# A chunked delta-rule attention kernel: 64x64 blocks of two batches in place of 32x32 blocks, other buffers and another lead-in

### What does this kernel compute?

```python
# 1: attention, B, H, S, D = 4, 8, 768, 48
k_n = k / (norm(k) + 1e-06)
for t in range(S):
    y[:, :, t] = q_t @ state
    v_old = k_t @ state
    state = state + beta_t * outer(k_t, v_t - v_old)
x = y.transpose(0, 2, 1, 3).reshape(3072, 384)
# 2: soft mixture of experts, E, slots = 8, 32 (4 per expert), F = 1024
logits = x @ phi
d = softmax(logits, axis=0); c = softmax(logits, axis=1)
slot_out[e] = relu((d.T @ x)[e] @ w1[e]) @ w2[e]
x = c @ slot_out
# 3: feed forward, d_ff = 2048
h = x @ w_in
out = maximum(0.01 * h, h) @ w_out
```

### What was edited?

- State change, old values and old outputs work on two heads at once: the state is kept as a block-diagonal 128 x 96 matrix for each pair of heads, and VectorE adds only the two diagonal blocks, in two instructions. New values, outputs, scores, grams, cross terms and joins work on 64x64 blocks of two batches; for those GpSimd builds block-diagonal operands per tile (`bridge`, `first_half`, `whole_t`). Each kind of product is 16 calls for a tile, where it was 32.
- The cross terms and joins are made per tile, one step ahead, not in a round per four tiles. Scores and turned queries are made one step ahead, not nine. The turned keys stay in their ring of ten tiles.
- The turned outputs of a tile are made one step later. Tile 0 skips the products with the zero state.
- The block of small loads is gone: ScalarE's queue loads constants and phi, GpSimd's queue beta.
- w2 of the first four experts is loaded in 32 pieces, two per step from step 1; before, two of the four were loaded in the lead-in and the others after the attention stage.
- In the lead-in TensorE makes additional products of zeros (`keep_warm`).
- In the feed-forward stage each output tile has its own signal when its products are done.

```diff
...
+RING_K = LEAD + 3
+RING_Q = 3
+RING_V = 3
...
+    def keep_gram(eng, copy, t):
+        eng.wait_ge(g_full, t + 1)
+        for b in range(B):
+            last = copy(gram[t // GROUP % 2][part(b), :, t % GROUP, :].rearrange("p (h r) c -> p r h c", r=2),
+                        deep[part(b), gram_banks(t), 0:HP * SECOND].rearrange(
+                            "p r (h b c) -> p r h b c", b=2, c=C)[:, :, :, b % 2, :])
+        last.then_inc(g_ready, 1)
...
+        pieces = [(e, f) for e in range(persistent["first_w2"], persistent["w2_sb"][0].shape[1])
+                  for f in range(persistent["w2_sb"][0].shape[2])]
+        for g in range(FIRST - 2, NTILE):
+            if (t := tile(g + LEAD + 3)) is not None:
                 if t >= RING_K:
                     sp.wait_ge(dS_full, t - RING_K + 1)
                 load(k_raw, RING_K, k, t, D, k_loaded)
+            if (t := tile(g + 4)) is not None:
                 if t >= RING_Q:
                     sp.wait_ge(qT_full, t - RING_Q + 1)
                 load(q_raw, RING_Q, q, t, D, q_loaded)
...
+            if (t := tile(g + 3)) is not None:
+                if t == RING_V:
+                    sp.wait_ge(u_full, 1)
+                elif t > RING_V:
+                    sp.wait_ge(resid_ready, t - RING_V)
+                load(v_raw, RING_V, v, t, D, v_loaded)
+            if g >= 1:
+                for i in range(2 * g - 2, min(2 * g, len(pieces))):
+                    e, f = pieces[i]
+                    sp.dma_start(persistent["w2_sb"][0][:, e, f], w2[e].rearrange("(f p) n -> p f n", p=P)[:, f]).then_inc(
+                        persistent["w2_sb_loaded"][0], 16)
         sp.wait_ge(qT_full, NTILE)
-        sp.wait_ge(inv_t_made, NBATCH)
-        sp.wait_ge(inv_t_ready, NBATCH)
+        sp.wait_ge(join_full, NTILE)
+        sp.wait_ge(early_ready, NTILE)
         for e in range(persistent["early_w1"]):
...
+        for b in range(B):
+            for a in range(GROUP):
+                here = beta[b].rearrange("h (m a t) -> a h m t", a=GROUP, t=C)[a]
+                pool.dma_start(beta_s[b * C + a:(b + 1) * C:GROUP], here).then_inc(beta_loaded, 16)
+        nc.gpsimd.memset(state[:], 0.0).then_inc(state_ready, 2)
...
+        def blocks(dst, src, mask):
+            shape = [P, H, 2, HALF]
+            return nc.gpsimd.tensor_tensor(dst[:, :, :, 0:HALF], src.unsqueeze(2).to_broadcast(shape),
+                                           mask.unsqueeze(1).unsqueeze(3).to_broadcast(shape), ALU.mult)
+        def slots(ring, t):
+            return ring.rearrange("p (h a) c -> p h a c", a=GROUP)[:, :, t % GROUP, 0:HALF]
+        for g in range(FIRST, NTILE + 1):
+            if (t := tile(g + 1)) is not None:
                 pool.wait_ge(v_loaded[t % RING_V], 16 * B * (t // RING_V + 1))
                 pool.wait_ge(norm_ready, t // GROUP + 1)
                 own = v_raw[:, t % RING_V]
                 norms = norm_tok[t // GROUP % 2][:].rearrange("p (h a) -> p h a", a=GROUP)[:, :, t % GROUP]
                 nc.gpsimd.tensor_tensor(own, own, norms.unsqueeze(2).to_broadcast([P, H, D]), ALU.mult).then_inc(v_scaled, 1)
...
+            if (t := tile(g + 1)) is not None:
+                pool.wait_ge(inv_tok_ready, t // GROUP + 1)
+                pool.wait_ge(join_full, t)
+                blocks(first_half, slots(inv_tok[:], t), own_minus).then_inc(first_ready, 1)
+            if (t := tile(g + 2)) is not None:
+                pool.wait_ge(g_ready, t + 1)
+                pool.wait_ge(cross_full, t)
+                blocks(bridge, gram[t // GROUP % 2][:, :, t % GROUP, 0:HALF], rows_late).then_inc(bridge_ready, 1)
+            if (t := tile(g + 1)) is not None:
+                pool.wait_ge(inv_t_made, t // GROUP + 1)
+                if t >= 2:
+                    pool.wait_ge(u_full, t - 1)
+                blocks(whole_t[t % 2], slots(inv_t[t // GROUP % 2][:], t), own_batch).then_inc(early_ready, 1)
+            m = batch_at(g, UNPACK)
+            if m is not None:
+                if m:
+                    pool.wait_ge(inv_tok_ready, m)
+                    pool.wait_ge(inv_t_made, m)
+                nc.gpsimd.memset(inv, 0.0).then_inc(inv_clear, 1)
+            if (t := tile(g - 3)) is not None:
+                pool.wait_ge(turn_ready, t + 2)
+                nc.gpsimd.tensor_copy(logits_tok[:, t, :], x_turn[(t + 1) % 2][:, DM:]).then_inc(logits_kept, 1)
...
     @block.tensor
     def _(pe):
...
+        pairs = [(p, b) for p in range(HP) for b in range(B)]
+        both = [(h, c) for h in range(H) for c in range(2)]
...
         def old_values(g):
...
+            pe.wait_ge(state_ready, 2 * g + 2)
+            if g > 1:
+                pe.wait_ge(turn_ready, g - 1)
+            for p, b in pairs:
+                last = nc.tensor.matmul(mixed[part(b), two_heads(p)], k_t[:, g % RING_T, p, part(b)], state[:, b, p, :],
+                                        start=True, stop=True)
             last.then_inc(kS_full, 1)
         def old_outputs(g):
             if g > 0:
...
+                pe.wait_ge(x_ready, g)
+            for p, b in pairs:
+                nc.tensor.matmul(kept[part(b), two_heads(p)], q_t[:, g % 3, p, part(b)], state[:, b, p, :],
                                  start=(p == 0), stop=False, skip_group_check=True)
+        def cross_terms(g, t):
+            pe.wait_ge(blocks_ready, 4)
+            pe.wait_ge(inv_t_made, t // GROUP + 1)
+            pe.wait_ge(bridge_ready, t + 1)
+            pe.wait_ge(kT_ready, done(g + LEAD + (1 if g >= 0 else 2)))
+            for h, c in both:
+                last = nc.tensor.matmul(turned[0][half(c), h * HALF:(h + 1) * HALF], bridge[half(c), h].rearrange("p b c -> p (b c)"),
+                                        inv_t[t // GROUP % 2][half(c), h * GROUP + t % GROUP, HALF:], start=True, stop=True)
+            last.then_inc(cross_full, 1)
+        def join(g, t):
+            pe.wait_ge(cross_ready, t + 1)
+            pe.wait_ge(first_ready, t + 1)
+            pe.wait_ge(qT_ready, t + 1 if g >= 0 else t + 2)
+            for h, c in both:
+                last = nc.tensor.matmul(turned[1][half(c), h * HALF:(h + 1) * HALF],
+                                        first_half[half(c), h].rearrange("p b c -> p (b c)"), cross[half(c), h, :],
+                                        start=True, stop=True)
+            last.then_inc(join_full, 1)
         def new_values(g):
...
+            if g:
+                pe.wait_ge(resid_ready, g)
+            else:
+                pe.wait_ge(v_scaled, 1)
+            pe.wait_ge(early_ready, g + 1)
+            pe.wait_ge(join_ready, g + 1)
+            values = resid[g % 2] if g else v_raw[:, 0]
+            for h, c in both:
+                last = nc.tensor.matmul(mixed[half(c), own_heads(h)], whole_t[g % 2][half(c), h].rearrange("p b c -> p (b c)"),
+                                        values[half(c), h, :], start=True, stop=True)
             last.then_inc(u_full, 1)
-        def grams(t):
+        def state_change(g):
+            pe.wait_ge(u_ready, g + 1)
+            pe.wait_ge(m_ready, g + 1)
+            pe.wait_ge(g_ready, done(g + LEAD))
+            for p, b in pairs:
+                last = nc.tensor.matmul(deep[:, b, two_heads(p)],
+                                        k_raw[part(b), g % RING_K, 2 * p:2 * p + 2, :].rearrange("p r d -> p (r d)"),
+                                        u[g % 2][part(b), 2 * p:2 * p + 2, :].rearrange("p r d -> p (r d)"), start=True, stop=True)
+            last.then_inc(dS_full, 1)
+        def outputs(g):
+            for h, c in both:
+                last = nc.tensor.matmul(kept[half(c), own_heads(h)], m_t[half(c), h, :], u[g % 2][half(c), h, :],
+                                        start=(g == 0 and h == 0), stop=True, skip_group_check=True)
+            last.then_inc(y_full, 1)
...
+        def turned_outputs(t):
+            pe.wait_ge(x_ready, t + 1)
+            if t > 0:
+                pe.wait_ge(turn_ready, t)
+                logits(t - 1)
+            for f in range(KD):
+                last = nc.tensor.transpose(mixed[:, f * P:(f + 1) * P], x_all[:, t, f * P:(f + 1) * P], ident)
+            last.then_inc(turn_full, 1)
+        def causal_scores(g, t):
+            if g >= 0:
+                pe.wait_ge(state_ready, 2 * g + 4)
+            else:
+                pe.wait_ge(g_ready, done(g + LEAD))
             pe.wait_ge(kT_ready, t + 1)
             pe.wait_ge(qT_ready, t + 1)
-            for p, par, b in pairs:
-                own = of_pair(k_t, t % RING_T, p, par, b)
-                last = nc.tensor.matmul(turn[part(b), par, p * C:(p + 1) * C], own, own, start=True, stop=True)
+            for h, c in both:
+                p, par = divmod(h, 2)
+                rows = slice(par * SECOND, par * SECOND + D)
+                last = nc.tensor.matmul(deep[half(c), 2 + par, p * SECOND:(p + 1) * SECOND], k_t[rows, t % RING_T, p, half(c)],
```

(190 more changed lines are left out.)

318 lines of the change are left out of this document (90 added, 228 removed).

### What does the profiler show before the change?

How to read it: one execution, slowest core, us unless ns; L and a number is a source line. 1 busy time by engine, 2 the same in 40 slices (tenths; PEclk the granted TensorE clock), 3 DMA queues, 4 the chain that set the end, 5 groups by cost and what they waited for, 6 DMA issues and landing times. The chain is left out here.

```text
span 789.5 us, 34239 instructions
## 1 busy us (share of the span) xinstructions
PE 601.1 (76%) x15839; PEld 525.4 (67%) x15839; DVE 300.8 (38%) x611; ACT 207.5 (26%) x386; POOL 40.4 (5%) x64
## 2 busy tenths in 40 slices
PE   0764676786677678767875776676999999999997
PEld 0653565675666567656765662332999999999997
DVE  0172333233324323332421115326555555565553
ACT  0331121121111111210110111214454444454442
POOL 2000100010000001100100000003000000000000
PEclk9995566567555555655555557698899999999999
DMA  1447432111112200001105109992001010100001
GB/s 31 89 79 204 83 64 44 35 33 35 34 35 48 48 17 15 17 15 20 21 9 201 46 4 356 376 390 76 1 1 40 0 40 0 40 9 30 23 18 41
DMA packets 97394, 52.63 MB, mean 67 GB/s; under 512 B 80368, under 2 KB 93808, under 8 KB 96880
## 3 DMA queue, kind: packets, MB, share of 16 engines
q1 hardware_dynamic: 97264, 50.60, 23.0%
HBM read 45.86 MB, written 4.72 MB: 64 GB/s over the span
## 5 line engine op out<-in xcount | busy, mean ns | idle before, releaser
L879 PE MATMUL out_ps<-w_hi,g_hi 128*128 128x384 f32 x384 | 130.4, 340 | 6.9 <-DVE out_sb L932 4.9
L880 PE MATMUL out_ps<-w_lo,g_hi 128*128 128x384 f32 x384 | 129.9, 338 | 0.0
L881 PE MATMUL out_ps<-w_hi,g_lo 128*128 128x384 f32 x384 | 129.8, 338 | 0.0
L920 DVE TENSOR_TENSOR g_full<-leaked,h_ps 128x512 f32<-128x512 f32 x96 | 65.9, 688 | 99.3 <-ACT leaked L895 99.1
L895 ACT ACTIVATE leaked<-h_ps 128x512 f32<-128x512 f32 x96 | 57.3, 598 | 119.1 <-PE h_ps L868 119.1
L879 PEld LDWEIGHTS out_ps<-w_hi,g_hi 128*128 128x128 f32 x384 | 72.6, 189 | 9.3 <-ACT out_sb L906 5.3
L880 PEld LDWEIGHTS out_ps<-w_lo,g_hi 128*128 128x128 f32 x384 | 72.6, 189 | 3.6
L881 PEld LDWEIGHTS out_ps<-w_hi,g_lo 128*128 128x128 f32 x384 | 72.6, 189 | 0.0
L925 DVE TENSOR_TENSOR g_lo<-g_full,g_hi 128x512 fp32r<-128x512 f32 x96 | 65.7, 684 | 0.2
L900 ACT CAST g_hi<-g_full 128x512 fp32r<-128x512 f32 x96 | 58.8, 612 | 0.6 <-DVE g_full L920 0.5
L488 DVE TENSOR_TENSOR state<-state,deep 128x768 f32<-128x768 f32 x24 | 22.9, 954 | 90.4 <-PE deep L250 90.4
(11 more groups left out here) (114 smaller groups left out, 768.8 us busy)
## 6 DMA issues: line engine op xcount, KB each, us to landing
w<-in_moe_w_dram SPq DMA_DIRECT2D x16, 1536.0 KB, 15.5
k_raw<-in_k_dram SPq DMA_DIRECT2D x96, 48.0 KB, 2.1
q_raw<-in_q_dram SPq DMA_DIRECT2D x96, 48.0 KB, 2.1
v_raw<-in_v_dram SPq DMA_DIRECT2D x96, 48.0 KB, 2.1
out_dram<-out_sb SPq DMA_DIRECT2D x24, 192.0 KB, 1.9
w_in_sb<-in_moe_w_in_dram SPq DMA_DIRECT2D x1, 3072.0 KB, 16.2
w_out_sb<-in_moe_w_out_dram SPq DMA_DIRECT2D x4, 768.0 KB, 17.5
beta_s<-in_beta_dram SPq DMA_DIRECT2D x16, 6.0 KB
```

The source lines that it names most:

```text
L879: nc.tensor.matmul(out_ps[i][:, 0:DM], hi, w_hi[:, k, :], start=(k == 0), stop=False)
L880: nc.tensor.matmul(out_ps[i][:, 0:DM], hi, w_lo[:, k, :], start=False, stop=False)
L881: last = nc.tensor.matmul(out_ps[i][:, 0:DM], lo, w_hi[:, k, :], start=False, stop=(k == KF - 1))
L920: nc.vector.tensor_tensor(g_full[k % 2][:], leaked[k % 2][:], h_ps[k % SLOTS][:], ALU.max).then_inc(max_done, 1)
```

### How long did it take before?

| what | value |
|---|---|
| time, median of 3 runs | 792.66 us (791.66 to 792.74) |
| profiled execution, its own time | 791.24 us |
| span of its core | 789.5 us |
| TensorE (PE) busy | 601.1 us, 76% |
| VectorE (DVE) busy | 300.8 us, 38% |
| ScalarE (ACT) busy | 207.5 us, 26% |
| GpSimd (POOL) busy | 40.4 us, 5% |
| PE matrix products recorded | 15,839 |
| mean granted TensorE clock | 0.751 |
| largest groups of PE in the attention stage | L258 38.3 us, L289 35.7 us, L232 33.0 us, L250 31.4 us |

### What was expected?

TensorE was taken to set the attention stage's pace, by work at the half clock and idle time on issue. Gains of 72 + 60 + 32 + 3 = 167 us, less 2 us, gave 628 us, range 580 to 685 us.

### Did it help?

The edit saved 25.6% of the run time.

The changed kernel takes 590.41 us (median of 4 runs, 586.95 to 602.33), the kernel before 792.42 us (791.66 to 792.74). The ratio is 0.7439, 95% interval 0.739 to 0.7487. The ratios in this document leave out a run that lies over 1.5% above the fastest of its kernel, as the one of 602.33 us here. The profiled executions span 591.8 us and 789.5 us.

What follows compares the result with a forecast made beforehand.

Steps and rivals of the forecast that it cites:

- the stops are a wait for instructions: Attention stage: TensorE's stops every 128 products or so, put on issue, fit a wait for instructions.
- The stops: Attention stage: halving products from about 593 to about 305 a step removes most stops, about 3 us a step, 72 us.
- TensorE's busy time hardly falls, the rest about the same: Attention stage: blocks are larger, so busy time hardly falls; two-head state products cost more, the rest about the same.
- The slower case of the forecast: Attention stage: wider products fill TensorE at the half clock, steps take 17.5 us, about 802 us; chance of slower 0.03.
- GpSimd's copies on the path of the state: Attention stage, in the slower case: GpSimd's three new block copies per step land on the path of the state.
- The clock: Attention loop: with stops gone it holds full speed about half of the time, 2.5 us a step, 60 us.
- The lead-in: Ahead of step 0: small loads split off, shorter work per tile, less traffic; step 0 near 54 us, 32 us less.
- The feed-forward signals: Feed-forward stage: the new signals give perhaps 3 us.
- The later w1 load: A w1 load that comes later costs 2 us.

### Why the forecast came out in its range, and which terms were off

The kernel went from 792.4 to 590.4 us. The forecast was 628 us with a range of 580 to 685 us, so the time lies in the range, 38 us below the likeliest case.

**Main cause.** A step of the attention loop makes about 305 products on TensorE, as the profile records them, where it made 593. TensorE no longer outruns its instructions, and because it hardly stops it holds the full clock most of the time. In the 24 steps of the loop its idle time fell from 106.8 to 7.7 us and its clock rose from 0.57 to 0.92, and the loop fell from 389.5 to 248.8 us. With the products cut up again to 561 a step, and all else as changed, the kernel took 794.1 us, 1.0025 of the kernel before (0.9996 to 1.0054); that it is so near 1 is chance, as its loop was 63 us longer and the rest 59 us shorter. With only old values and old outputs split head by head, 64 products a step more at the same array time, it took 0.8557 of it, against 0.7439 for the changed kernel.

**The forecast that the stops are a wait for instructions held.** In the kernel before, TensorE made 128 products (256 instructions with their weight loads), stopped, and made 128 more. Its timeline in a round of cross terms:

```profile
401.94 1.91 PE L268 MATMUL turn<-inv_tok,gram 32*32 32x16 f32 x128 [1.56 <-issue]
405.68 0.41 PE L268 MATMUL turn<-inv_tok,gram 32*32 32x16 f32 x16 [1.84 <-issue]
```

The next block began 3.74 us after this one, 29 ns a product, while the array took 15 ns. What the stops wait for shows in the packets of the instruction queue. With the 64 products a step added, 19 of the loop's 22 pauses over 0.5 us ended 1.24 to 1.58 us after a packet had landed, and a multiple of 256 instructions lay from each of these to the next. The packets began no closer than 3.23 us in the loop of the kernel before, 3.79 us in the median. As an estimate from these rows, a step of 305 products takes 2.4 packets, one every 4.3 us in a step of 10.2 us, and one of 369 would take 2.9, one every 3.5 us, which lies between these two figures. The instruction queue moved 118 packets of 16.4 KB in the kernel before, 64 in the changed one and 111 in the one cut up to 561. The Trainium skill, page "Runtime: NRT & Kernel Launch", section "Instruction fetch mechanics", says that instructions are refilled in 16 KiB blocks of 256. The trace agrees: 16.4 KB a packet, and stops at multiples of 256. The page calls the cost of crossing a block mostly hidden. Here it was not: a block of short products is used up in 1.9 us and the next takes 3.7 us.

**The stops were taken at 3 us a step, 72 us in all.** They were 106.8 / 24 = 4.4 us of idle time a step, and 99 us of it went. This term was too small by 27 us.

**"TensorE's busy time hardly falls, the rest about the same" was wrong in its reason.** At the same clock the work rose, a term that the forecast had put at nothing but for the state products. At the half clock the state change went from 1.24 to 2.04 us a step, new values from 1.50 to 1.94 us, and old values from 0.68 to 1.28 us from start to start. Adding all kinds from stretches of the changed kernel at the half clock gives an estimated 17.7 us for a full step, more than the 16.3 us that a step took before with its stops. At the full clock a step takes (198.71 - 107.20) / 9 = 10.2 us. So by this estimate the loop would have gained nothing without the clock. The slower case of the forecast, 17.5 us a step, was right about the size of the work and fell on the clock; its other half, GpSimd's copies on the path of the state, did not show, as TensorE has no wait for GpSimd in the loop.

**The clock was taken at 60 us and gave far more.** The forecast had this gain from a loop at full speed about half of the time. The clock was 1.00 from 80 to 210 us and 0.92 over the loop. Busy time fell by 42 us, and that is the net of the higher clock and the larger work. Put apart with the estimate above, 24 steps at the half clock are 425 us, 144 us more than the 280.8 us of before, and the clock took back 186 us. So the forecast had two terms far off, the work at about nothing and the clock at 60 us, with opposite signs, and that the total fell in the range is in part luck. That stops drive the clock was shown directly: with the same products and a longer copy on ScalarE, for which TensorE waited 27.7 us in all, busy time rose by 58 us and the clock fell to 0.74. The zeros in the lead-in do not matter measurably: without them the loop's clock was 0.92 as well. The Trainium skill, page "TensorE: Matmul & The Clock Gate", section "What's actually happening", says that the default state is throttled and that activity releases the throttle. The trace agrees: 1.00 from 100 to 200 us of the changed kernel, where TensorE is 97% busy, and 0.57 to 0.77 over the loops of the kernels that stop.

**The lead-in, the stretch ahead of step 0, was taken at 32 us and gave 46.7 us.** VectorE's first transpose of the grams shows where, in the kernel before and then in the changed one:

```profile
38.13 1.96 DVE L402 STREAM_TRANSPOSE lower<-gram 128x1024 f32<-128x1024 f32 x1 [3.52 <-ACT gram L364]
```

```profile
15.81 1.95 DVE L525 STREAM_TRANSPOSE lower<-gram 128x1024 f32<-128x1024 f32 x1
```

22.3 us were gained up to there (no block of small loads in front, keys alone in the first tiles). The inverses behind it take about as long in both. From their end to step 0 it was 30.6 us (55.8 to 86.4) and is 8.1 us (31.6 to 39.7): two rounds of 256 products with stops, 4.29 us the longest, beside the w2 load, gave way to two of 32. How much of the lead-in belongs to which part of the change was read from the traces and not tried.

**The feed-forward signals were taken at 3 us; the stage became 8.5 us shorter.** The wait of TensorE for the copies of the output tiles, 4.9 us in five, is gone from the list. The rest (the wait ahead of the stage's first product fell from 6.9 to 5.2 us, busy time from 227.8 to 226.1 us) was not isolated.

**The later w1 load was taken at 2 us and cost nothing visible.** The mixture stage waits 4.2 us for it, 4.3 us before, and the stage became 1.8 us shorter.

The terms against the forecast: 99 for 72, 42 for 60 (clock and work together), 46.7 for 32, 8.5 for 3, and a gain of 1.8 for a loss of 2. They add up to 198 us for 165.

Open is why the clock of the changed kernel still falls at some places. Near 213 us it goes to the half with only two waits, of 0.4 and 0.3 us, listed since 200 us. So stops lower the clock, but they are not all that does.

### What carries over to other kernels?

Where TensorE makes many small products and its idle time is put on issue, look whether the stops come at a fixed count of instructions and end a fixed time after a packet of the instruction queue. If so, the number of instructions is what to cut, and larger blocks can win even with more work in the array. Price a stop at more than its own length: here 24 us more of idle time made the loop 82 us longer, because the clock went with it. And when blocks are merged, price the work at both clocks, since the gain may hang on the clock alone.

### What was not expected of the hardware?

- 128 products of 32x32 blocks ran in 1.91 us, and the block behind them began only 3.74 us after they had begun. Stops of this kind ended 1.2 to 1.6 us after a packet of the instruction queue had landed.
- 64 products on 128-row, 32-column blocks with 48 moving columns take as long (0.71 us from start to start) as 32 with 96. On 32-row blocks with 128-column weights 64 take 3.66 us and 32 take 2.04 us at the half clock: there the number of products with their weight loads counts.
- Twenty-three waits of 2.1 us at most, 27.7 us in all, took the mean clock of a loop from 0.92 to 0.74.
